# Other block combinations and orders between the two blocks, and the transposes of u ahead of the last quarter of x @ w_in

### Which function is being tuned?

```python
# attention: batch 2, 8 heads, 768 tokens, head dimension 64; 8 global and 96 local keys
scores = scale * q @ k.T + bias             # masked with keep, then softmax
x = softmax(scores) @ v                     # -> 1536 tokens x 512
# first block: w_in 512 x 1024, w_out 1024 x 512
h = x @ w_in
e = exp(h - max(h)); sm = e / (sum(e) + 1e-9); solu = h * sm
ln = (solu - mean(solu)) / sqrt(var(solu) + 1e-6) * g_ln        # "u" in the kernel
x = ln @ w_out                              # "project"
# second block: w_in 512 x 2048, w_out 2048 x 512
h = x @ w2_in
return (h * sigmoid(h)) @ w2_out
```

### Which lines change?

The order of the seven projections and the combinations they take are others: T2 = T3 + B11, T1 = B22 - T2 and T4 = B21 - T2 are now each made from the one before, so that the second projection takes T3 and the third T2. Of the combinations of u, GpSimd makes T3 and T4 (T3 of the first group in step 9 of the loop) and VectorE T2 and T1; those of x are all made by VectorE, and the sum that GpSimd made for the corner (`complete_corner`) is gone. The first projection moves into the last step of the loop, the second ahead of the last x @ w_in, and the last two projections stand between the first products of the second block. In each tile of the loop the transposes of u stand ahead of the last quarter of x @ w_in, their copies on ScalarE ahead of the exponential, and VectorE copies the second turned probabilities ahead of the third mask. ScalarE loads its table for Silu before the second block. The rest, not shown, is memory: the buffers of the parts of weights and activations are laid out anew, and waits and counters follow.

```diff
-    PROJECT = ((A11, B11), (S4, B22), (A12, B21), (S2, T2), (S3, T3), (S1, T1), (A22, T4))
+    PROJECT = ((A11, B11), (S3, T3), (S2, T2), (S4, B22), (A12, B21), (S1, T1), (A22, T4))
 ...
     def home(slot):
 
-        return {B11: (0, 0), T1: (0, 0), T3: (0, 1), B21: (1, 0), T4: (1, 0), B22: (1, 1), T2: (1, 1)}[slot]
+        return {B11: (0, 0), T2: (0, 0), T3: (0, 1), B21: (1, 0), T4: (1, 0), B22: (1, 1), T1: (1, 1)}[slot]
 
 ...
-            def mix_u(g, slot):
-
-
-                b12, b22 = u_block(g, T3), u_block(g, B22)
-                if slot == T3:
-                    pool.wait_ge(u_first_mixed, g + 1)
-                    pool.wait_ge(u_copied[1], GROUP_TILES * (g + 1))
-                    to, plus, minus = b12, b22, b12
-                elif slot == T2:
-                    pool.wait_ge(u_mixed, u_mixed_count(g, T3))
-                    pool.wait_ge(slot_done, 7 * g + 2)
-                    to, plus, minus = b22, b22, u_block(g, T1)
-                else:
-                    pool.wait_ge(u_mixed, u_mixed_count(g, T2))
-                    pool.wait_ge(slot_done, 7 * g + 3)
-                    to, plus, minus = u_block(g, B21), u_block(g, B21), b22
-                nc.gpsimd.tensor_tensor(to, plus, minus, ALU.subtract).then_inc(u_mixed, 1)
-
-            def complete_corner(g):
-
-                pool.wait_ge(project_mixed, project_mix_count(g, "u4"))
-                pool.wait_ge(project_kept, kept_count(g, "corner"))
-                nc.gpsimd.tensor_tensor(x_block(g, T3), x_block(g, T3), kept_mix[:, :, :], ALU.add).then_inc(corner_done, 1)
-
-            def mix_first_x(slot):
-
-                b11, b12 = x_block(0, B11), x_block(0, T3)
-                b21, b22 = x_block(0, B21), x_block(0, B22)
-                if slot == T1:
-                    pool.wait_ge(corner_done, 1)
-                    pool.wait_ge(x_set_done, x_set_count(0, B11))
-                    to, plus, minus = b11, b12, b11
-                elif slot == T3:
-                    pool.wait_ge(first_x_mixed, x_mixed_count(T1))
-                    pool.wait_ge(project_mixed, project_mix_count(0, 22))
-                    to, plus, minus = b12, b22, b12
-                elif slot == T2:
-                    pool.wait_ge(first_x_mixed, x_mixed_count(T3))
-                    pool.wait_ge(x_set_done, x_set_count(0, B22))
-                    to, plus, minus = b22, b22, b11
-                else:
-                    pool.wait_ge(first_x_mixed, x_mixed_count(T2))
-                    pool.wait_ge(x_set_done, x_set_count(0, B21))
-                    to, plus, minus = b21, b21, b22
-                nc.gpsimd.tensor_tensor(to, plus, minus, ALU.subtract).then_inc(first_x_mixed, 1)
+            def mix_third_u(g):
+
+                for r in range(2):
+                    pool.wait_ge(u_copied[r], GROUP_TILES * (g + 1))
+                b12 = u_block(g, T3)
+                nc.gpsimd.tensor_tensor(b12, u_block(g, B22), b12, ALU.subtract).then_inc(u_third_mixed, 1)
+
+            def mix_fourth_u(g):
+
+                pool.wait_ge(u_second_mixed, g + 1)
+                pool.wait_ge(slot_done, 7 * g + 5)
+                b21 = u_block(g, B21)
 ...
+                elif i == 9:
+                    mix_third_u(0)
 ...
             T = TILES
-            mix_u(0, T3)
             rstd(T - 2)
             norm_u(T - 2)
-            mix_u(0, T2)
             rstd(T - 1)
             norm_u(T - 1)
-            mix_u(0, T4)
-            complete_corner(0)
-            mix_u(1, T3)
-            mix_first_x(T1)
-            mix_u(1, T2)
-            mix_first_x(T3)
-            mix_first_x(T2)
-            mix_first_x(T4)
-            mix_u(1, T4)
+            mix_fourth_u(0)
             sum_weights(0)
-            complete_corner(1)
+            mix_third_u(1)
+            mix_fourth_u(1)
             split_out_low(0)
             for j in range(STEPS):
                 sum_weights(j + 1)
@@ -991,18 +968,19 @@
                 if n == 0:
                     pe.wait_ge(wp_done, 7)
                     pe.wait_ge(masked_done, PAIRS * TILES)
 ...
+                if i == TILES - 1:
+                    project(0)
                 hidden(i - 1, 0)
                 turn_probs(i, 1)
                 hidden(i - 1, 1)
                 turn_probs(i, 2)
                 hidden(i - 1, 2)
                 turn_probs(i, 3)
+                turn_u(i - 2, 0)
+                turn_u(i - 2, 1)
                 hidden(i - 1, 3)
                 for p in range(PAIRS):
                     values(i, p)
-                turn_u(i - 2, 0)
-                turn_u(i - 2, 1)
 
             def keep_warm(n):
 
 ...
 
             T = TILES
-            project(0)
+            project(1)
             for k in range(KD):
                 hidden(T - 1, k)
             turn_u(T - 2, 0)
             turn_u(T - 2, 1)
-            project(1)
             project(2)
             project(3)
             turn_u(T - 1, 0)
             turn_u(T - 1, 1)
-            for n in range(4, 7 * GROUPS):
+            for n in range(4, 12):
                 project(n)
-            for n in (1, 6, 2, 7, 5, 4, 3):
-                product(0, n)
+            product(0, 1)
+            product(0, 6)
+            project(12)
+            product(0, 2)
+            product(0, 7)
+            project(13)
+            product(0, 5)
+            product(0, 4)
+            product(0, 3)
             use(0, 11)
 ...
+            def load_silu():
+
+                nc.scalar.activation(wait_mark[:, 7:8], st(C_POW), ACT.Silu)
 
             def step(i):
 
@@ -1313,9 +1299,9 @@
                     slot_high(0)
                 elif i == TILES - 1:
                     slot_high(1)
+                copy_u(i - 2)
                 hidden_exp(i - 1)
                 x_high(i)
-                copy_u(i - 2)
 
 ...
+            def mix_second_u(g):
+
+                dve.wait_ge(slot_done, 7 * g + 1)
+                dve.wait_ge(u_third_mixed, g + 1)
+                b11 = u_block(g, B11)
+                nc.vector.tensor_tensor(b11, u_block(g, T3), b11, ALU.add).then_inc(u_second_mixed, 1)
+
             def mix_first_u(g):
 
-                dve.wait_ge(slot_done, 7 * g + 1)
-                dve.wait_ge(u_copied[0], GROUP_TILES * (g + 1))
-                b11, b12 = u_block(g, B11), u_block(g, T3)
-                nc.vector.tensor_tensor(b11, b12, b11, ALU.subtract).then_inc(u_first_mixed, 1)
+                dve.wait_ge(slot_done, 7 * g + 4)
+                dve.wait_ge(u_second_mixed, g + 1)
+                b22 = u_block(g, B22)
+                nc.vector.tensor_tensor(b22, b22, u_block(g, T2), ALU.subtract).then_inc(u_first_mixed, 1)
 
             def mix_project(g, what):
 
 
-                at = {11: 2, "u2": 3, "u3": 4, 22: 5, "u4": 5, 21: 6}[what]
-                fresh = project_ps[(7 * g + at) % 2]
+                at, to, kept = {"sum": (1, kept_sum[:, :, :], kept_part), "u3": (2, kept_sum[:, :, :], kept_sum),
+                                "third": (3, x_block(g, T3), kept_seventh), 11: (4, x_block(g, B11), kept_part),
+                                22: (5, x_block(g, B22), kept_sum), 21: (6, x_block(g, B21), kept_sum)}[what]
                 dve.wait_ge(project_done, 7 * g + at + 1)
-                if what == 11:
-                    dve.wait_ge(project_kept, kept_count(g, "part"))
-                    to, kept = x_block(g, B11), kept_part
-                elif what == "u2":
-                    after(dve, corner_done, g)
-                    to, kept = kept_mix[:, :, :], kept_part
-                elif what == "u3":
-                    dve.wait_ge(project_mixed, project_mix_count(g, "u2"))
-                    to, kept = kept_sum[:, :, :], kept_mix
-                elif what == 22:
-                    dve.wait_ge(project_mixed, project_mix_count(g, "u3"))
-                    to, kept = x_block(g, B22), kept_sum
-                elif what == "u4":
-                    to, kept = kept_mix[:, :, :], kept_mix
-                else:
-                    to, kept = x_block(g, B21), kept_sum
-                nc.vector.tensor_tensor(to, fresh, kept[:, :, :], ALU.add).then_inc(project_mixed, 1)
+                if what == "sum":
+                    dve.wait_ge(project_kept, kept_count(g, "seventh"))
+                elif what in ("u3", 22):
 ...
                 mask(i + 1, 0)
                 mask(i + 1, 1)
+                copy_probs_t(i, 1)
                 mask(i + 1, 2)
-                copy_probs_t(i, 1)
                 mask(i + 1, 3)
                 reciprocals(i + 1, 0)
                 if i == 5:
@@ -1653,13 +1631,11 @@
                     wp_low(S2)
                 elif i == 8:
                     wp_low(S4)
-                elif i == TILES - 1:
-                    slot_low(0)
                 copy_probs_t(i, 3)
                 reciprocals(i + 1, 1)
-                if i == TILES - 1:
-                    mix_first_u(0)
                 hidden_max(i - 1)
```

(154 more changed lines are left out.)

117 lines of the change are left out of this document (61 added, 56 removed).

### Where does the old version spend its time?

The page is one execution under the profiler, slowest core; times in us unless marked ns, Lnnn a source line. Parts: engine busy times, 40 slices in busy tenths (PEclk is TensorE's granted clock), DMA queues, the critical chain, the costliest instruction groups (busy, mean ns, idle before and its releaser), DMA issues.

```text
span 498.2 us, 7903 instructions
## 1 busy us (share of the span) xinstructions
PE 470.0 (94%) x2758; PEld 409.1 (82%) x2758; DVE 328.4 (66%) x702; ACT 274.5 (55%) x574; POOL 239.1 (48%) x302
## 2 busy tenths in 40 slices
PE   7999989999998999868789999999999999999997
PEld 5677767777777999858778999888999899998896
DVE  6876647777656678999876675656655556455642
ACT  5986678876675565253555444564445544445422
POOL 6434687975444760997644224442244422443200
PEclk9999999999999999999999999999999999999999
DMA  8993233333110020000421022211216112220003
GB/s 243 272 293 105 79 96 71 92 95 98 40 40 1 0 86 2 0 0 1 168 86 56 30 84 86 85 28 58 86 64 234 28 58 84 86 84 1 0 1 126
DMA packets 14936, 39.19 MB, mean 79 GB/s; under 512 B 1872, under 2 KB 1872, under 8 KB 14896
## 3 DMA queue, kind: packets, MB, share of 16 engines
q1 hardware_dynamic: 14736, 38.31, 24.3%
q10 hardware_dynamic: 160, 0.37, 0.3%
HBM read 35.53 MB, written 3.15 MB: 78 GB/s over the span
## 4 chain that ended last, share of the span: by engine, by line
PE 70%; DVE 10%; issue 9%; ACT 4%; POOL 4%; DMA 2%; SPq 0%; DVEq 0%; POOLq 0%; ACTq 0%
PE hidden_ps L1122 22%; PE odd_ps L1145 9%; PE side_ps L1145 9%; PE even_ps L1145 9%; PE hidden_ps L969 9%; PE odd_ps L952 4%; PE odd_ps L922 3%; POOL u_f L773 2%; PE side_ps L981 2%; PE even_ps L1005 2%; DVE solu L1676 2%; ACT probs L1213 1%; DVE logits L1560 1%; DVE u_slot_lo L1598 1%; PE even_ps L911 1%
## 5 line engine op out<-in xcount | busy, mean ns | idle before, releaser
L862 POOL TENSOR_TENSOR wo_lo<-w_raw,wo_hi 128x512 fp32r<-128x512 f32 x32 | 42.4, 1346 | 142.1 <-ACT wo_hi L1402 142.1
L1414 ACT ACTIVATE act_hi<-mix_c 128x384 fp32r<-128x384 f32 x64 | 33.6, 526 | 98.0 <-DVE mix_c L1791 97.6
L660 POOL TENSOR_SCALAR probs<-probs,exp_inv 128x232 f32<-128x232 f32 x88 | 45.5, 534 | 25.6 <-DVE exp_inv L1573 23.6
L1213 ACT ACTIVATE probs<-logits,low_logit 128x232 f32<-128x232 f32 x96 | 45.7, 477 | 5.5 <-DVE low_logit L1560 2.8
L1791 DVE TENSOR_TENSOR mix_u<-hidden_ps,mix_p 128x384 f32<-128x384 f32 x16 | 8.9, 557 | 52.8 <-PE hidden_ps L1122 52.8
L969 PE MATMUL hidden_ps<-w_in_hi,x_hi 128*128 128x512 f32 x96 | 41.6, 433 | 1.6 <-DVE x_lo L1666 1.6
L1796 DVE TENSOR_TENSOR act_lo<-mix_c,act_hi 128x384 fp32r<-128x384 f32 x64 | 37.6, 589 | 7.6 <-ACT mix_c L1415 6.8
L969 PE MATMUL hidden_ps<-w_in_hi,x_lo 128*128 128x512 f32 x96 | 37.9, 395 | 0.0
L969 PE MATMUL hidden_ps<-w_in_lo,x_hi 128*128 128x512 f32 x96 | 37.7, 393 | 0.0
L1598 DVE TENSOR_TENSOR u_slot_lo<-u_f,u_slot_hi 128x1536 fp32r<-128x1536 f32 x14 | 34.1, 2440 | 4.3 <-ACT u_slot_hi L1279 4.3
L922 PE MATMUL odd_ps<-identity,probs 128*116 128x128 f32 x192 | 29.3, 275 | 6.3 <-DVE probs_t L1585 5.4
(11 more groups left out here) (210 smaller groups left out, 1467.2 us busy)
## 6 DMA issues: line engine op xcount, KB each, us to landing
w_raw<-w SPq DMA_DIRECT2D x16, 1024.0 KB, 4.9
v_sb<-v_win SPq DMA_DIRECT2D x12, 448.0 KB
k_raw<-k_t SPq DMA_DIRECT2D x23, 232.0 KB, 3.8
out<-out_sb SPq DMA_DIRECT2D x12, 256.0 KB, 2.0
q_raw<-q_t SPq DMA_DIRECT2D x23, 128.0 KB, 3.6
w_in_raw<-w_in SPq DMA_DIRECT2D x4, 512.0 KB, 8.2
w_out_f<-w_out SPq DMA_DIRECT2D x4, 512.0 KB, 7.8
k_raw<-k_t ACTq DMA_DIRECT2D x1, 232.0 KB, 3.4
```

Of the source, the lines that this page charges most:

```text
L660: last = nc.gpsimd.tensor_scalar(probs[p][:, e, :], probs[p][:, e, :], exp_inv[:, p, e:e + 1], 0.0, ALU.mult, ALU.add)
L862: nc.gpsimd.tensor_tensor(wo_lo[j % 2][:, c, :], w2_raw[j % 2][:, c, BANK:2 * BANK], wo_hi[j % 2][:, c, :].bitcast(F32), ALU.subtract).the ...
L1213: last = nc.scalar.activation(probs[p][:, e, :], logits[b][:, e, :], ACT.Exp, scale=-1.0, bias=low_logit[:, b, e:e + 1], accum_out=exp_sum ...
L1414: nc.scalar.activation(act_hi[c][:, :], mix_c[c][:, :], ACT.Silu)
```

### What were the times without the change?

| | |
|---|---|
| median of three runs | 501.9 us |
| the profiled execution's own time | 500.33 us |
| its span | 498.2 us |
| TensorE (PE) busy | 470.0 us, 94% |
| VectorE (DVE) busy | 328.4 us, 66% |
| ScalarE (ACT) busy | 274.5 us, 55% |
| GpSimd (POOL) busy | 239.1 us, 48% |
| granted TensorE clock | full in every slice |
| `solu` on VectorE (L1676) | 12 times, mean 1224 ns |
| low part of a slot of u on VectorE (L1598) | 14 times, mean 2440 ns |
| combination of u on GpSimd (L773) | 6 times, mean 4507 ns |
| chain that ended last | PE 70%, DVE 10%, issue 9%, ACT 4%, POOL 4% |

### What happened to the run time?

The kernel now needs 1.4% more time.

The kernel became slower: 509.5 us median of four runs (508.36 to 510.07) against 502.1 us before, a ratio of 1.0145 with a 95% interval of 1.0108 to 1.0182. The forecast was 494.5 us.

What follows compares the result with a forecast made beforehand. The prediction took TensorE to bound the kernel, at full clock, so only idle time could be saved: -4 - 7 - 1.6 + 5 = about -7.5 us, giving 494.5 us, with a range of 488 to 501.5.

Steps and rivals of the forecast that it cites:

- -4 (loop): Loop over tiles: 5.4 us of waits for turned probabilities nearly all gone, transposes even, one GpSimd addition; 4 us less.
- -7 (projections and first products): Main idle stretch of TensorE, 200 to 260 us: idle time falls from 12.7 us to about 5.5.
- -1.6 (a wait in the last step): Last step of the loop: TensorE's wait of 1.6 us goes, since project(0) covers it.
- +5 (a new wait behind the loop): Loop's end: project(1), ahead of the last x @ w_in, waits for a low part from VectorE; adds about 5 us.
- I expect 12.7 us of idle to become about 5.5: 200 to 260 us: about 30 us of operations leave GpSimd, and two projections fill the start of the last block.
- the 6 us more that the prediction gave it: 200 to 260 us: VectorE gets about 6 us more work from the operations taken from GpSimd.
- The clock: TensorE throughout: its clock is fully granted, so only its idle time can be saved.
- nearly all: Tile loop: copying turned probabilities ahead of a mask should remove nearly all of TensorE's nine waits, 5.4 us in all.
- I count that as even: Tile loop: early transposes of u no longer cover the x_lo wait, but solu no longer waits for them; no net change.
- The slower end that the prediction named: VectorE's unbroken chain delays every projection, x_lo costs 0.5 us more per tile, the 5 us stay; 508 us. Slower: chance 0.08.

### Why was the prediction wrong?

The prediction said 494.5 us, as a sum of -4 (loop), -7 (projections and first products), -1.6 (a wait in the last step) and +5 (a new wait behind the loop). The kernel took 509.5 us against 502.1, outside the range of 488 to 501.5.

**The main cause is a load that the change made late.** The weights of the second block's step 1 were loaded only when the last projection was done. The change placed the last two projections between the first products, as cover for VectorE's work, and so moved their end from 239.0 to 248.0 us. The load landed at 253.1; ScalarE had the first activation in its queue behind it, VectorE the mixes behind the activation, and TensorE stood still for 8.75 us. With that load issued after the ninth projection, the last to read the weights in the memory that the load overwrites, and nothing else altered but a wait that keeps this safe, the changed kernel took 500.6 us, 8.9 us less. With the projections put back ahead of the products and the load left late it took 502.5 us. The load was late in this order too, only less so: with the second projection's low part made earlier as well, the same order took 498.1 us with the late load and 494.2 with the early one.

**The step that failed is "I expect 12.7 us of idle to become about 5.5".** This was the idle time of TensorE from 200 to 260 us, the term of -7. It priced VectorE's and GpSimd's work and took the spread projections for a gain, without asking what else waits for a projection to be done. The idle time became 15.6 us; with the early load alone it was 7.0. What it said of GpSimd was right: it had 29.5 us less to do, and VectorE's low parts of u fell from 2.44 to 2.03 us each, so that VectorE was busy 8 us less in all and not the 6 us more that the prediction gave it. (In the rows that the prediction read, the low part of 3.38 us from 207.31 took its extra time beside GpSimd's 2.54 us combination of x, which ended at 209.07, and hardly beside the 5.01 us one that began at 209.04; the change takes both from GpSimd.) In a kernel with the early load, the second projection's low part made earlier, the projections together, ScalarE's high parts behind x_hi and GpSimd's order changed, the fastest of the study at 487.7 us, the same stretch has 4.0 us of idle. The size was there; a wait for DMA, which no row of VectorE shows, stood in front of it.

**The clock was a term put at nothing.** The prediction took it as fully granted, so that only idle time counted. With the same 2758 matmuls TensorE was 5.9 us busier, 475.9 against 470.0, and the clock was below full behind the waits at 74, 169, 207, 235 and 259 us.

**The +5 us behind the loop was right as a wait and too small as a cost.** The second projection waited 4.95 us for its low part, by the very queue that the prediction listed (a maximum, a combination, the solu operation, x_lo and the mean on VectorE). Not foreseen was that TensorE's clock fell to half in that wait: the projection took 6.3 us and not 4.3. With the wait filled by multiplications whose result is thrown away, it took 4.3 us, and the kernel about 2.5 us less by the ratios, though one of its five executions was as slow as the changed kernel. With the low part made in the idle time of the last step, the kernel took 504.9 us, 4.6 less.

**The loop: one term right, one wrong by a tile.** The copy of the turned probabilities ahead of the mask, alone on the kernel before, gave 496.5 us, a gain of 5.4 us, where the prediction had "nearly all" of 5.4 for it. "I count that as even" of the transposes of u was wrong as the change has them: all the loop's changes together gave 499.7 us, so the transposes and their copies cost about 3 us. About 1 us of it is spread over the tiles and 2 us are in one tile. In step 4 ScalarE makes two high parts of w_out, for which it waits, and then, with the change, the copies of u ahead of the exponential; x_lo came late, TensorE waited 0.92 and 1.82 us, and ran at half the clock behind that. With the two high parts behind x_hi, the loop's changes together gave 496.2 us. The count "even" then holds as a sum: on the fastest kernel of the study the early transposes gain 1.8 us in that tile and cost 1.2 in the others, 487.7 us against 488.5 with late ones, which is no difference clear of noise.

**The 1.6 us of the last step**, a wait for x_lo that the first projection was to cover, went as said; a wait of 0.45 us for that projection's own low part stands in its place.

**The slower end that the prediction named** was a VectorE in an unbroken chain that delays every projection, with x_lo 0.5 us dearer in each tile. It had nearly the right time (508 us) for a reason that did not occur: VectorE was not full between 240 and 260 us, it was busy 7.1 us of 20. Of its parts, the 5 us stayed, and x_lo did cost more, 2.6 us in three waits, but not 0.5 us in each tile. That its number came near is luck.

### What carries over to other kernels?

When work is moved on the engine that sets the time, list everything that waits for its end, loads into memory that it frees above all; a wait on "all are done" should name the last reader of the very memory that is overwritten. Price a new wait of TensorE with the work behind it at half the clock, and read the granted clock in narrow windows, since a mean of 0.976 hid losses of 1.6 to 2 us each. And test the parts of a change by themselves: here one line was worth 5.4 us, and the rest of the same loop's changes took about 3 of them back.

### What did the runs show of the hardware?

TensorE's clock has two levels in these rows, 1.00 (2.4 GHz) and 0.50 (1.2 GHz), with values between them only as the mean of a window in which it changed. It falls after TensorE has been idle or lightly used, and it can fall while TensorE still waits: in the changed kernel it was 0.81 from 164 to 168 us, with TensorE busy 0.00. How long the wait was does not settle it. The profiled execution of the kernel before had waits of 1.87, 3.02 and 1.96 us in its projections and stayed at 1.00 in every slice; in the profile of the kernel before with only the copy of the turned probabilities moved, with the same code there, a wait of 3.01 us was followed by 0.83 and 0.75 (212 to 220 us). A wait of 1.83 us, behind the small matmuls of the values, was followed by a fall in four profiles (the next projection took 5.9 us) and by 1.00 in two with the same code there (4.3 us). What decides it was not tried. The Trainium skill, in "TensorE: Matmul & The Clock Gate", Part 1, says that activity is what releases a throttle that is the default; by that page the filled wait should keep the clock, and the trace agrees, with 1.00 from 164 to 180 us.

VectorE does not merely slow down beside GpSimd, it stands still, and only in some operations. The timeline of the changed kernel, GpSimd first, then VectorE:

```profile
222.84 4.08 POOL L785 TENSOR_TENSOR u_f<-u_f 128x1536 f32<-128x1536 f32 x1 [19.10 <-DVE u_slot_lo L1580]
...
223.48 0.95 DVE L1608 TENSOR_TENSOR kept_sum<-odd_ps,kept_sum 128x768 f32<-128x768 f32 x1
224.34 3.40 DVE L1710 TENSOR_TENSOR own_x_lo<-x_f,own_x_hi 128x768 fp32r<-128x768 f32 x1
```

The sum that reads PSUM took its usual 0.95 us in the middle of GpSimd's operation. The low part with both inputs in SBUF, which takes 0.95 us elsewhere, began at 224.34 and ended at 227.74, that is 0.82 us after GpSimd had ended at 226.92. It is the same in the kernel before: low parts of this shape that began at 203.99, 210.62 and 224.81 us took 3.39, 4.25 and 3.39 us, and each ended 0.81 to 0.82 us after the GpSimd operation that was under way when they began. The Trainium skill, in "GPSIMD Engine Reference", section 1, has the SBUF interfaces shared with VectorE, with contention for instructions that have two SBUF inputs; the trace agrees, and adds that the price is nearly the rest of GpSimd's operation.
